# Expert products of a float32 mixture of experts: the matmuls of the low parts moved behind those of the high part, with the wait for the low part between them

### What is the reference?

```python
def _moe_ref(x, w_gate, w_noise, noise, w1, w2):
    ...
    for e in range(E):
        for k in range(2):
            mask = top2[:, k] == e
            ...
            h = np.maximum(x[mask] @ w1[e], 0.0)
            out[mask] += top2_w[mask, k, None] * (h @ w2[e])

def _moe2_ref(x, w_gate, w1, w2):
    ...
    for e in range(E):
        mask = expert_idx == e
        ...
        h = np.maximum(xe @ w1[e], 0.0)
        out[mask] = gate_w[mask, None] * (h @ w2[e])
```

### Which lines change?

Both products now run in two passes. The first pass has all the matmuls whose stationary operand is the high part, and starts when the high part is there (`x_high`, `h_high`). Between the passes TensorE waits for the low part (`x_split`, `h_split`), and the second pass has the matmuls with the low part. In `first_product` the wait stands in the first of the two halves only. The number of matmuls and their operands are the same; the other waits ahead of the products are the same.

```diff
--- before.py
+++ after.py
@@ -1590,12 +1590,15 @@
             mm = pe.transpose(self.ps_x[:, cc, :], xg[:, cc * P:(cc + 1) * P], self.ident[:, :])
         mm.then_inc(self.s("xt_done"), 1)
 
-    def product(self, pe, out, parts):
+    def product(self, pe, out, parts, t, low):
 
 
         for i, (a_hi, a_lo, b_hi, b_lo) in enumerate(parts):
             pe.matmul(out, a_hi, b_hi, start=(i == 0), stop=False)
             pe.matmul(out, a_hi, b_lo, start=False, stop=False)
+        if low is not None:
+            pe.wait_ge(self.s(low), t + 1)
+        for i, (a_hi, a_lo, b_hi, b_lo) in enumerate(parts):
             mm = pe.matmul(out, a_lo, b_hi, start=False, stop=(i == len(parts) - 1))
         return mm
 
@@ -1612,7 +1615,7 @@
         piece = self.piece_of(pe, t)
         at = (piece & NCHUNK) * 2
 
-        pe.wait_ge(s("x_split"), t + 1)
+        pe.wait_ge(s("x_high"), t + 1)
         pe.wait_ge(s("turned"), t * 2 + 2)
         pe.wait_ge(self.sem("split"), piece + (DC + NSTAGE))
         for f in range(2):
@@ -1620,7 +1623,7 @@
             mm = self.product(pe, self.ps_h[:, f, :],
                               [(self.x_hi[:, cc, :], self.x_lo[:, cc, :], weights[:, at + cc, cols],
                                 weights[:, at + (cc + NCHUNK), cols])
-                               for cc in range(DC)])
+                               for cc in range(DC)], t, "x_split" if f == 0 else None)
             mm.then_inc(s("l1_done"), 1)
 
     def second_product(self, pe, t, end=False):
@@ -1630,14 +1633,14 @@
         piece = self.piece_of(pe, t)
         at = (piece & NCHUNK) * 2 + DC
 
-        pe.wait_ge(s("h_split"), t + 1)
+        pe.wait_ge(s("h_high"), t + 1)
         pe.wait_ge(s("y_ready"), t + 1)
         pe.wait_ge(self.sem("split"), piece + (NCHUNK + NSTAGE))
         self.product(pe, self.ps_y[:, :],
                      [(h_hi[:, fc, :], h_lo[:, fc, :],
                        weights[:, at + fc // 2, (fc % 2) * 512:(fc % 2 + 1) * 512],
                        weights[:, at + (fc // 2 + NCHUNK), (fc % 2) * 512:(fc % 2 + 1) * 512])
-                      for fc in range(FC)]).then_inc(s("l2_done"), 1)
+                      for fc in range(FC)], t, "h_split").then_inc(s("l2_done"), 1)
 
     def park(self, act, t):
```

### What does the profiler show before the change?

One profiled execution on the slowest core, in us unless ns is written; L12 is line 12 of the kernel. 1 busy time (PEld: TensorE's weight loads), 2 busy tenths in 40 slices (PEclk: granted clock), 3 DMA queues, 4 the chain that ended last, 5 costly groups with the idle time before them and its releaser, 6 DMA issues.

```text
span 1163.7 us, 29685 instructions
## 1 busy us (share of the span) xinstructions
PE 1083.5 (93%) x7939; PEld 877.4 (75%) x7940; DVE 643.8 (55%) x1360; ACT 280.2 (24%) x534; POOL 315.2 (27%) x473
## 2 busy tenths in 40 slices
PE   5888787999999999999999999989889999999994
PEld 4766576788888888888888888855668887878783
DVE  2768585555553552644636446317875346576860
ACT  3566311121221212122121212214211212121211
POOL 2004313322222232322323332211133222333321
PEclk8889798999999999999999999999999999999998
DMA  8999964877685675866857666557387447777951
GB/s 342 352 323 312 334 220 147 224 216 214 187 238 140 208 209 140 235 190 164 239 162 217 199 164 190 147 124 219 116 256 235 147 156 229 236 244 231 311 175 61
DMA packets 126991, 245.87 MB, mean 211 GB/s; under 512 B 17455, under 2 KB 70879, under 8 KB 126961
## 3 DMA queue, kind: packets, MB, share of 16 engines
q1 hardware_dynamic: 48608, 112.38, 29.4%
q10 hardware_dynamic: 61728, 90.25, 24.4%
q0 software_dynamic: 16624, 42.88, 16.9%
HBM read 169.51 MB, written 76.73 MB: 212 GB/s over the span
## 4 chain that ended last, share of the span: by engine, by line
PE 68%; DMA 11%; DVE 8%; issue 5%; ACT 3%; DVEq 3%; ACTq 1%; SPq 0%; POOL 0%; POOLq 0%
PE moe_ps_h L1597 10%; PE moe_ps_y L1597 10%; PE moe_ps_y L1599 10%; PE moe_ps_h L1599 10%; PE moe_ps_h L1598 10%; PE moe_ps_y L1598 10%; DMA moe_h_moved<-h_d 4%; DMA h_d<-moe_h_turned 2%; PE moe_ps_x L1590 2%; DMA k_sb<-in_k 2%; DVE weights L141 2%; PE ps_s L680 1%; ACT pr L883 1%; DVEq L1478 1%; ACTq L1657 1%
## 5 line engine op out<-in xcount | busy, mean ns | idle before, releaser
L1597 PE MATMUL moe_ps_h<-weights,moe_x_hi 128*128 (+1 forms) x640 | 252.5, 395 | 16.4 <-DVE moe_x_lo L1687 16.4
L1597 PE MATMUL moe_ps_y<-weights,moe_h_hi 128*128 (+1 forms) x624 | 251.4, 403 | 10.6 <-DVE moe_h_lo L1707 7.7
L1599 PE MATMUL moe_ps_h<-weights,moe_x_lo 128*128 (+1 forms) x640 | 250.7, 392 | 0.0
L1598 PE MATMUL moe_ps_h<-weights,moe_x_hi 128*128 (+1 forms) x640 | 250.6, 392 | 0.0
L1599 PE MATMUL moe_ps_y<-weights,moe_h_lo 128*128 (+1 forms) x624 | 245.0, 393 | 0.0
L1598 PE MATMUL moe_ps_y<-weights,moe_h_hi 128*128 (+1 forms) x624 | 244.3, 391 | 0.0
L1707 DVE SCALAR_TENSOR_TENSOR moe_h_lo<-moe_h_moved,moe_h_hi 128x256 fp32r<-128x256 f32 x312 | 111.6, 420 | 233.4 <-ACT moe_h_hi L1671 233.4
L1671 ACT ACTIVATE moe_h_hi<-moe_h_moved 128x1024 fp32r<-128x1024 f32 x78 | 82.7, 1061 | 384.6 <-PE moe_ps_y L1599 313.9
L147 DVE TENSOR_TENSOR weights<-stage,weights (+1 forms) x128 | 156.8, 1225 | 19.7 <-DVE weights L141 19.7
L1597 PEld LDWEIGHTS moe_ps_h<-weights,moe_x_hi 128*128 128x128 f32 x640 | 121.0, 189 | 47.8 <-issue 16.7
L1597 PEld LDWEIGHTS moe_ps_y<-weights,moe_h_hi 128*128 128x128 f32 x624 | 118.1, 189 | 35.1 <-issue 7.0
(11 more groups left out here) (259 smaller groups left out, 853.9 us busy)
## 6 DMA issues: line engine op xcount, KB each, us to landing
stage<-in_w SPq DMA_DIRECT2D x128, 512.0 KB, 4.6
h_d<-moe_h_turned ACTq DMA_DIRECT2D x80, 512.0 KB, 4.1
moe_h_moved<-h_d ACTq DMA_DIRECT2D x320, 128.0 KB
v_sb<-in_v SPq DMA_DIRECT2D x24, 520.0 KB, 5.5
k_sb<-in_k SPq DMA_DIRECT2D x24, 512.0 KB, 6.2
x_d<-zero SPq DMA_DIRECT2D x27, 260.0 KB, 5.2
q_sb<-in_q SPq DMA_DIRECT2D x24, 256.0 KB, 4.6
x_d<-x_sb ACTq DMA_DIRECT2D x24, 256.0 KB, 5.9
```

The lines of the kernel that those rows point to most:

```text
L1597: pe.matmul(out, a_hi, b_hi, start=(i == 0), stop=False)
L1598: pe.matmul(out, a_hi, b_lo, start=False, stop=False)
L1599: mm = pe.matmul(out, a_lo, b_hi, start=False, stop=(i == len(parts) - 1))
```

### What were the times without the change?

| | us |
|---|---|
| time, median of 3 runs (1163.91 to 1166.90) | 1166.44 |
| time of the profiled execution | 1165.77 |
| its span in the trace | 1163.7 |
| TensorE (PE) busy | 1083.5 (93%) |
| VectorE (DVE) busy | 643.8 (55%) |
| ScalarE (ACT) busy | 280.2 (24%) |
| GpSimd (POOL) busy | 315.2 (27%) |
| mean granted TensorE clock, share of full | 0.972 |

### Faster or slower?

Run time went down by 0.64%.

| | before | after |
|---|---|---|
| median of 20 executions each, us | 1165.33 | 1158.95 |
| lowest and highest, us | 1160.06, 1176.96 | 1150.07, 1162.84 |
| time of the profiled execution, us | 1165.77 | 1158.69 |
| span in the trace, us | 1163.7 | 1156.6 |

The ratio of after to before is 0.9936, with a 95% interval from 0.9917 to 0.9956: the changed kernel is faster by 7.5 us (5.1 to 9.7). The medians differ by 6.4 us and the means by 7.4 us; where nothing else is said, a gain in this text is the one of the ratio. The two profiled executions differ by 7.1 us, about as much.

What follows compares the result with a forecast made beforehand. TensorE's waits for low parts were taken as the only place to gain: 9.1 us for x plus 3.7 for h, 12.8 together, less some 4, leaves about 9, from 1166.4 to 1157.5 us; range 1152 to 1164.

Steps and rivals of the forecast that it cites:

- the term for x: First products: 14 waits of TensorE for x_lo (16.4 us) each lose its making, 0.65 us; 9.1 us in all.
- the term for h: Second products: three waits for h_lo (7.7 us) lose 1.4, 1.4 and 0.9 us; 3.7 us in all.
- the 4 us taken off: Deduction from 12.8 us: a few waits shorter than the saving; second-layer VectorE behind, so earlier starts end in later waits.
- The bubble that was feared: New wait within a product, some 158 times, costs 0.1 us each, 16 us, giving 1173 us; slower by over 0.3%: 0.05.
- the last tile alone: Before the last tile, y of the tile before, ready about 0.9 us ahead of h_lo, becomes the new bound.

### Why was the prediction right, and where it missed?

**What was forecast.** TensorE gains nothing in the long middle of the first expert layer, where it never waits; it gains where it waits for a low part, by the time in which VectorE makes that part; 12.8 us in all, of which 4 are given back; 1157.5 us from 1166.4, a gain of 9. Measured: 1165.33 to 1158.95 us, ratio 0.9936 (0.9917 to 0.9956), a gain of 7.5 us. The direction and the range held, and so did the way in which the gain arises, a low part made under leading matmuls; the size of the term for x did not, nor did each wait of the term for h. That the total came so near owes something to luck: the term for x was 9.1 us against 4.7 (1.6 to 7.7) measured, and the 4 us taken off, a guess that no row sized, made up for most of it.

**The main cause.** All or most of the gain is made in the few tiles ahead of the loop of each expert layer. There TensorE, ScalarE and VectorE take turns on one chain: transposes, high part, low part, product. The change takes the low part out of that chain and makes it under the matmuls of the high part. Two experiments show it. With the change made in those tiles alone, and the low part awaited ahead of each product in the loops as before, the kernel took 1158.76 us, ratio 0.9930 (0.9904 to 0.9955): 8.2 us less (5.2 to 11.2), as much as the whole change within the intervals. With the low parts of those tiles made twice on VectorE, the kernel before went from 1166.4 to 1178.0 us and waits at the start of the first layer grew by just the added work (1.41 to 2.14 us for x, 2.69 to 4.16 us for h), while the changed kernel's waits stayed at 0.69 and 1.9 us, and its time was 13.7 us lower. That the loops add nothing rests on the traces below; no kernel had the change in the loops alone.

**The order of the matmuls.** With the new order but the wait for the low part ahead of the product the kernel took 1166.6 us, ratio 1.0006 (0.9983 to 1.0029). So it is the earlier start that gains, and not the order.

**The bubble that was feared.** A wait within each product could have cost 0.1 us each time, 16 us in all (there are 80 first and 80 second products, of which 78 second ones were counted). The first matmul behind it starts 0.23 us after the one ahead, as everywhere, and a tile takes 11.35 us before and after. When it was satisfied the wait cost nothing.

**The term for x was sized too large.** It counted 14 waits at 0.65 us, 9.1 us. With the change in the first product alone the kernel was 4.7 us faster (1.6 to 7.7), and the waits ahead of that product shrank from 16.4 to 11.1 us. Two things made the difference, and only the first was named in the 4 us taken off.

In the later part of the second layer VectorE is full in the tiles that bring four weight splits. There its turns of h (L1698 before, L1701 after) come at a fixed distance, first in the trace before:

```profile
1063.58 1.31 DVE L1698 STREAM_TRANSPOSE moe_h_turned<-moe_ps_h 128x512 f32<-128x512 f32 x2
...
1075.82 1.30 DVE L1698 STREAM_TRANSPOSE moe_h_turned<-moe_ps_h 128x512 f32<-128x512 f32 x2
```

and in the trace after:

```profile
1069.68 1.31 DVE L1701 STREAM_TRANSPOSE moe_h_turned<-moe_ps_h 128x512 f32<-128x512 f32 x2
1070.91 0.65 DVE L1690 TENSOR_TENSOR moe_x_lo<-moe_ps_x,moe_x_hi 128x512 fp32r<-128x512 f32 x1
1071.48 0.67 DVE L141 TENSOR_SCALAR weights<-stage  x1
1072.32 1.23 DVE L147 TENSOR_TENSOR weights<-stage,weights  x1 [0.17 <-DVE weights L141]
...
1075.46 1.42 DVE L1710 SCALAR_TENSOR_TENSOR moe_h_lo<-moe_h_moved,moe_h_hi 128x256 fp32r<-128x256 f32 x4
1077.88 0.69 DVE L141 TENSOR_SCALAR weights<-stage  x1 [0.99 <-issue]
...
1081.89 1.31 DVE L1701 STREAM_TRANSPOSE moe_h_turned<-moe_ps_h 128x512 f32<-128x512 f32 x2
```

1075.82 - 1063.58 = 12.24 us before and 1081.89 - 1069.68 = 12.21 us after, for a tile whose matmuls need 11.35 us. In between VectorE has four weight splits of 2.0 us each, the low parts, and one gap of 1 us (most likely the reading of tables, which the profile doesn't count as busy). TensorE's wait there comes from the difference of the two rates. An earlier start of one product is followed by a wait for the next turn: the gain is not one low part for each of the seven waits. From the first product at 869.01 to the one at 1125.93 the kernel before took 256.9 us, the changed one 255.3; the kernel with only the order changed took 255.0, so that even those 1.6 us are no more than traces differ by. This fits the kernel with the change ahead of the loops alone, which was no slower than the whole change though it still had six waits for x_lo, 4.1 us, there.

At the start of the first layer the turn of h stood in the way of the third product (trace after, VectorE, then TensorE):

```profile
162.42 1.33 DVE L1701 STREAM_TRANSPOSE moe_h_turned<-moe_ps_h 128x512 f32<-128x512 f32 x2
```

```profile
163.85 0.76 PE L1597 MATMUL moe_ps_h<-weights,moe_x_hi 128*128 128x512 f32 x1 [2.24 <-issue]
```

The turn ended at 163.75 and the product began 0.1 us later. In the trace before VectorE had the turn done sooner, at 161.58 + 1.31 = 162.89, and the wait was 2.03 us: here the change showed no gain at all. In the start of the second layer, too, the two waits ahead of first products were no shorter after the change (1.26 and 2.38 us, for x_hi and for the turn) than before (0.85 and 2.23 us).

**The term for h.** Its 3.7 us stand against 5.9 us (2.9 to 9.1) in the run with the change in the second product alone; within the interval, but its parts were not all as put. The wait at 179 us was to lose the whole 1.4 us of a low part. It went from 2.69 to 1.85 us, 0.84 us less. ScalarE in the trace after:

```profile
178.48 1.06 ACT L1674 ACTIVATE moe_h_hi<-moe_h_moved 128x1024 fp32r<-128x1024 f32 x1 [10.69 <-PE moe_ps_y L1602]
179.44 0.67 ACT L1685 ACTIVATE moe_y<-moe_ps_y,routes_gate 128x512 f32<-128x512 f32 x1
```

The product began at 180.21 us: 0.67 us after h_hi, which the profile names as its releaser, but 0.10 us after y of the tile before, which was ready at 180.11. Most likely y was the last to come, as the prediction had it for the last tile alone. There it held: the wait went from 2.77 to 2.05 us, 0.72 us less where 0.9 was forecast, with y as its releaser. The wait of 2.23 us for h_lo that ended at 838.80 is gone, where 1.4 was forecast; with the new order alone it was 1.17 us, so about 1 us of it varies between executions.

**What came back.** Waits for gathered rows grew from 2.3 to 5.2 us, which the prediction did not name. Some 1.9 us of it belong to the change: in the starts of the layers TensorE came early enough to find the gather as the next bound (0.9 us at 203, 1.0 us at 857). The other 1 us lies ahead of the first product.

### What carries over to other kernels?

When a product is a sum of terms and one operand part comes later than the others, put the terms that can do without it first and the wait between them: a wait that is satisfied within a chain of matmuls cost nothing here, and eight matmuls of 0.23 us covered a subtraction of 0.65 us. Size the gain by the waits of the serial stretches, where each wait is a link of one chain. Where an engine is full over a stretch and another waits for it each time (12.2 us of VectorE against 11.35 us of TensorE), an earlier start is not paid for each wait, since the full engine sets the pace; that less work on the full engine would help follows from this, but was not tried.

### What did the runs show of the hardware that was not expected?

A wait that grows can cost TensorE more than its own length. In one kernel VectorE made each low part twice in the tiles ahead of the loops, with the matmuls as in the kernel before. At the start of the first layer three waits for x grew by 0.7 us each, one by 0.1 and the one for h by 1.5, and the granted clock of TensorE from 140 to 210 us fell from 0.88 to 0.79 of full speed (over the 70 us from each kernel's first product, from 0.92 to 0.85). These are the windows of the kernel before, then of that run (us, PE, PEld, DVE, ACT, POOL busy with counts, granted clock, DMA share, GB/s):

```profile
140.00:210.00 70.00, 56.66 (x245) 45.00 (x245) 50.35 (x156) 11.23 (x16) 16.30 (x24) 0.88 0.62 201
```

```profile
140.00:210.00 70.00, 52.27 (x205) 41.07 (x204) 45.80 (x153) 10.52 (x15) 9.16 (x17) 0.79 0.53 178
```

The second product behind the long wait in that run shows the lower of the two levels, 1.2 GHz in place of 2.4:

```profile
187.73 0.79 PE L1597 MATMUL moe_ps_y<-weights,moe_h_hi 128*128 128x512 f32 x1 [4.16 <-DVE moe_h_lo L1718]
188.32 0.63 PE L1598 MATMUL moe_ps_y<-weights,moe_h_hi 128*128 128x512 f32 x1
188.75 0.63 PE L1599 MATMUL moe_ps_y<-weights,moe_h_lo 128*128 128x512 f32 x1
```

Two starts are 0.43 us apart there and 0.23 us at the full clock. Matmuls shown with over 0.6 us number 30 in the expert layers of the kernel before and 63 in this run; 33 more at 0.2 us each are 6.6 us. Together with the 4.3 us by which the waits for low parts grew in all, that is 10.9 us, near the 11.6 us by the medians (10.5 by the ratio) that this kernel lost. Over its six executions the granted clock was 0.963 on average, against 0.970 in 17 executions of the kernel before beside it. The Trainium skill, page "TensorE: Matmul & The Clock Gate", section "HAM oscillation — how this bites in real kernels", tells of the same in a kernel that waits for DMAs: the wait sends the clock back to half, and the work behind it runs slow. This trace agrees, here with a wait for VectorE: 0.43 us against 0.23 us from start to start behind a wait of 4.16 us.

In the kernel before a few matmuls behind the wait of 2.23 us for h_lo at 838.80 were slow as well (granted clock 0.50 from 840 to 842 us), and none at that place in the changed kernel. But the number of slow matmuls was 30 before, 24 after and 31 with the order alone, and 38, 38 and 43 in the traces of the three kernels with part of the change, which are faster, so for the 7.5 us of the change itself no share of the clock is shown. None is excluded either: the granted clock was 0.972 on average over 20 executions of the changed kernel and 0.969 over 25 of the kernel before, measured apart, and within each of these sets the slower executions tend to have the lower clock.
